# Output gate of a recurrent attention layer: loaded and passed through the sigmoid in two portions, with fewer filler matmuls at the start

## The diff under test

The first four tiles' gate (a third) is loaded and passed through the sigmoid at the start. The other two loads are issued after the exponential that closes the preparation, and their two sigmoids run in the third tile (`t == 2`), after the exponentials for the fourth tile, with the exponential's table loaded again behind them. VectorE waits for the portion that a tile needs, at that tile. The filler matmuls at the last two places before the first tile go from 6 and 4 to 3 and 1.

```diff
-START_WARM = (2, 5, 6, 4)
+START_WARM = (2, 5, 3, 1)
...
             act.dma_start(i96[:], gate_rows(i_gate)).then_inc(gates_in, 16)
-            for c in range(3):
+
+            def load_ogate(c):
                 act.dma_start(sig_o[:, 4 * c:4 * c + 4, :], o_gate[:, 4 * c:4 * c + 4, :]).then_inc(ogate_in[c], 16)
-            for c in range(3):
+
+            def open_gate(c):
                 act.wait_ge(ogate_in[c], 16)
                 act.activation(sig_o[:, 4 * c:4 * c + 4, :], sig_o[:, 4 * c:4 * c + 4, :], ACT.Sigmoid).then_inc(sig_ready, 1)
+
+            load_ogate(0)
+            open_gate(0)
             act.preload_act_table_set("natural_log_exp_and_others")
             act.wait_ge(m_ready, 1)
             act.wait_ge(col_copied, 1)
             act.activation(r96[:], m96[:], ACT.Exp, bias=m_col[:], scale=-1.0).then_inc(r_exp, 1)
+            for c in range(1, 3):
+                load_ogate(c)
...
                 if t + 1 < TILES:
                     exps_of(t + 1)
                     piece_lead(t + 1)
+                if t == 2:
+                    for c in range(1, 3):
+                        open_gate(c)
+                    act.preload_act_table_set("natural_log_exp_and_others")
...
                 if not is0(t):
                     dve.wait_ge(x_turned, t)
+                dve.wait_ge(sig_ready, t // 4 + 1)
                 dve.tensor_tensor(heads(xtile), heads(y_sb)[:, :, 0:HD],
                                   sig_o[:, bass.ds(t, 1), :].rearrange("p a (h n) -> p (a h) n", h=HEADS),
                                   ALU.mult).then_inc(gated, 1)
...
             dve.wait_ge(a_ready, 2)
-            dve.wait_ge(sig_ready, 3)
```

## What the kernel has to compute

```python
# attention, for each batch (2) and head (8), over S = 768 steps, head size 40
m_new  = max(f_gate[t] + m, i_gate[t])
f_stab = exp(f_gate[t] + m - m_new);  i_stab = exp(i_gate[t] - m_new)
C = f_stab * C + i_stab * outer(v[t], k[t]);  n = f_stab * n + i_stab * k[t]
y[t] = sigmoid(o_gate[t]) * (C @ q[t]) / max(abs(n . q[t]), 1)
# x: 1536 tokens x 320
h = x @ w_in                       # 320 x 2048
x = (h * tanh(softplus(h))) @ w_out
e = argmax(x @ w_gate)             # 8 experts
out = gate(x, e) * sigmoid(x @ w_output_gate)[e] * (relu(x @ w1[e]) @ w2[e])
```

## The kernel as it stood

| what | value |
|---|---|
| runs of the kernel | 509.03, 512.45, 519.76 us (median 512.45) |
| the profiled execution's own time | 510.89 us |
| its span in the profile | 509.2 us |
| mean granted TensorE clock, share of full speed | 0.954 |
| busy: TensorE / VectorE / ScalarE / GpSimd | 444.3 / 294.4 / 229.8 / 243.9 us |
| chain that ended last, by engine | TensorE 77%, VectorE 8%, issue 4%, GpSimd 4%, DMA 3% |
| 0 to 12.70 us | TensorE busy 3.82, ScalarE 4.84 us, DMA share 0.78, 240 GB/s |
| 12.70 to 25.50 us | TensorE busy 11.78, ScalarE 8.07 us, DMA share 0.66, 172 GB/s |

### Profiler output for the unedited kernel

The page is one execution under the profiler, slowest core; times in us unless marked ns, Lnnn a source line. Parts: engine busy times, 40 slices in busy tenths (PEclk is TensorE's granted clock), DMA queues, the critical chain, the costliest instruction groups (busy, mean ns, idle before and its releaser), DMA issues.

```text
span 509.2 us, 9799 instructions
## 1 busy us (share of the span) xinstructions
PE 444.3 (87%) x2902; PEld 408.8 (80%) x2903; DVE 294.4 (58%) x669; ACT 229.8 (45%) x502; POOL 243.9 (48%) x260
## 2 busy tenths in 40 slices
PE   3999899879999999999999670089999999999993
PEld 1588788779989998999899660058989898989893
DVE  4488888689986677667766826223333334343431
ACT  3655554378875676666656412222222323232310
POOL 3566866112222112111211635665978888987601
PEclk9999999979999999999999975579999999999999
DMA  7666767712210000000000114852445445542200
GB/s 240 173 183 169 202 177 226 187 41 79 68 43 1 1 2 0 0 0 0 0 0 0 41 43 147 239 179 68 150 142 169 126 143 131 164 127 96 89 9 0
DMA packets 39721, 49.08 MB, mean 96 GB/s; under 512 B 16012, under 2 KB 32784, under 8 KB 39696
## 3 DMA queue, kind: packets, MB, share of 16 engines
q1 hardware_dynamic: 34932, 39.68, 27.4%
q10 hardware_dynamic: 3276, 5.15, 3.4%
q0 software_dynamic: 1488, 3.95, 2.1%
HBM read 41.59 MB, written 8.22 MB: 98 GB/s over the span
## 4 chain that ended last, share of the span: by engine, by line
PE 77%; DVE 8%; issue 4%; POOL 4%; DMA 3%; SPq 2%; ACT 1%; DVEq 0%; POOLq 0%; ACTq 0%
PE ps L1214 18%; PE ps L1216 17%; PE ps L1215 17%; PE ps L1155 3%; PE ps L1368 3%; POOL scattered L529 3%; PE ps L1097 3%; PE ps L1162 2%; SPq L389 2%; PE ps L1230 2%; PE ps L1228 2%; PE ps L1341 2%; PE ps L1343 2%; PE ps L1255 2%; DMA qT_sb<-qT 1%
## 5 line engine op out<-in xcount | busy, mean ns | idle before, releaser
L441 POOL TENSOR_TENSOR wts<-stage,wts 128x1024 fp32r<-128x1024 f32 (+3 forms) x48 | 106.3, 2215 | 18.9 <-DVE xtile L862 15.9
L498 POOL TENSOR_SCALAR u_buf<-u_buf 128x384 f32<-128x384 f32 x64 | 34.9, 545 | 150.0 <-ACT u_buf L628 149.7
L1214 PE MATMUL ps<-wts,g_hi 128*128 128x320 f32 x192 | 61.5, 320 | 13.8 <-DVE g_lo L911 10.7
L894 DVE SCALAR_TENSOR_TENSOR n_buf<-u_buf 128x384 f32<-128x384 f32 x64 | 35.6, 556 | 46.9 <-POOL u_buf L498 46.9
L1216 PE MATMUL ps<-wts,g_lo 128*128 128x320 f32 x192 | 60.8, 317 | 0.0
L1215 PE MATMUL ps<-wts,g_hi 128*128 128x320 f32 x192 | 60.6, 316 | 0.0
L628 ACT ACTIVATE u_buf<-ps 128x384 f32<-128x384 f32 x64 | 31.3, 489 | 55.2 <-PE ps L1230 55.2
L1214 PEld LDWEIGHTS ps<-wts,g_hi 128*128 128x128 f32 x192 | 37.5, 195 | 15.6 <-DVE g_lo L911 11.5
L1214 PE MATMUL ps<-wts,hT 128*128 x152 | 48.5, 319 | 1.7 <-DVE hT L1059 1.7
L721 ACT ACTIVATE hT<-ps 128x512 fp32r<-128x512 f32 x38 | 20.7, 596 | 61.8 <-PE ps L1368 61.8
L1097 PE MATMUL ps<-mask_neg,ident_b 128*128 128x512 bf16 x59 | 22.4, 449 | 29.3 <-DMA scattered<-x,pos 25.1
(11 more groups left out here) (203 smaller groups left out, 1119.1 us busy)
## 6 DMA issues: line engine op xcount, KB each, us to landing
stage<-w SPq DMA_DIRECT2D x16, 512.0 KB
stage<-w SPq DMA_DIRECT2D x16, 480.0 KB
stage<-w SPq DMA_DIRECT2D x16, 256.0 KB
scattered<-pad_rows SPq DMA_DIRECT2D x19, 161.0 KB, 3.9
xs<-scattered ACTq DMA_DIRECT2D x19, 161.0 KB, 2.3
stage<-w SPq DMA_DIRECT2D x8, 320.0 KB
stage<-w_out SPq DMA_DIRECT2D x5, 480.0 KB
stage<-w_in SPq DMA_DIRECT2D x4, 512.0 KB
```

Source lines behind the costliest of these rows:

```text
L441: pool.tensor_tensor(lo[:], src[0:rows], hi[0:rows].bitcast(F32), ALU.subtract).then_inc(piece_lo, 1)
L498: pool.tensor_scalar(u_buf[b][:], u_buf[b][:], E20, 0.0, ALU.min, ALU.max).then_inc(c_done, 1)
L894: dve.scalar_tensor_tensor(out=n_buf[b][:], in0=u_buf[b][:], scalar=2.0, in1=u_buf[b][:], op0=ALU.add, op1=ALU.mult).then_inc(n_done, 1)
L1214: pe.matmul(out, lhs[0], rhs[0], start=first, stop=False)
```

## A guess before measuring

Bound: a latency-bound attention loop of 6.45 us a tile, opened by the q load. Terms -3.3 - 0.4 + 1.9 + 0.3 = -1.5 us, from 512.45 to about 511 us; predicted 510.5 us, range 505.5 to 515 us.

## Measured

The edit cost 5.0% of the run time.

The changed kernel takes 537.69 us (median of 6 runs, 536.51 to 567.08), the kernel before, run beside it, 516.54 us (median of 6 runs, 509.03 to 525.18). The ratio is 1.0495 with a 95% interval of 1.0426 to 1.0563: about 5% slower.

The account below looks back on a forecast made before the run.

Parts of the forecast that it names:

- The step that failed: Ahead of the first tile: the six fillers cut were mostly hidden behind the first exponentials, giving about 0.4 us.
- The rival: First tile or two: fewer fillers leave TensorE at half clock, ending about 515 us; chance 0.03 (slower by over 2%).
- The early start: Before the first tile: moving two thirds of the gate lets q land 2 to 4 us earlier, counted as 3.3 us.
- the prediction's own caveat: Before the first tile: the row-maxima transfer, issued at 7.33 us, and the first weight piece then become limits.
- The late sigmoids: Third tile: two sigmoids and two table loads take 5.1 us, so about 1.9 us goes back onto the chain.

## Afterwards

### Why the prediction was wrong

**The main cause.** TensorE ran through a long part of the attention at its lower level, 1.2 GHz, and the main cause that the runs show is the cut of six filler matmuls ahead of the first tile. In the profiled execution a tile took up to 11.5 us in place of 6.45 us, and the attention ended 31.6 us later. Three comparisons show the part of the cut. In two kernels that differ in these fillers alone (both with the gate in portions and with four more fillers in every tile) the medians are 519.22 us with them and 551.76 us without them, with no overlap in six runs each; the fastest runs are 515.6 and 523.2 us. With the gate in portions but the fillers put back, the two fastest of four runs took 521.2 and 521.7 us, 1.5% above the kernel before beside them where the whole change stood 4.95% above it, and the first tiles of the profiled one were fast. With the fillers cut alone and the gate as before, three of four runs took 529 to 540 us, beside 513 to 528 us for the kernel before on that chip; the fourth took 518.8 us. So the cut makes a slow entry into the tiles more likely; it does not bring it each time, and the fillers do not prevent it each time.

**The step that failed.** The prediction priced the fillers as work: "mostly hidden behind the first exponentials; they give about 0.4 us". As work they are small: six at 0.24 us each are about 1.5 us, an estimate from the trace before. What they also did was to keep TensorE occupied right up to the first tile, and that term was put at nothing in the sum. In place of a gain of 0.4 us the runs showed a loss: between the two kernels that differ in these fillers alone, 7.5 us by the fastest runs and 32.5 us by the medians. The profile before shows how close it was (TensorE's timeline):

```profile
13.25 2.21 PE L1097 MATMUL ps<-mask_neg,ident_b 128*128 128x512 bf16 x5
...
17.02 1.46 PE L1097 MATMUL ps<-mask_neg,ident_b 128*128 128x512 bf16 x6
```

A filler took 0.44 us at 13 to 15 us and 0.24 us at 17 us, so TensorE became fast only some 5 us ahead of the first tile's products at 20.9 us, and the fillers of which six were cut stood in just that time. Where TensorE had not become fast by then, or had fallen again, they could still raise it: with the gate in portions and the fillers put back, the granted clock was 0.50 at 17 to 18 us, during the six fillers, and 1.00 at 19 to 20 us, while with three in their place, in the changed kernel, the matmuls stayed long until 44 us. The Trainium skill (TensorE: Matmul & The Clock Gate, What's actually happening) says that the lower clock is the default state and activity releases it. The traces agree on the two levels, 0.63 and 0.38 us for a filler, and add that in one run 14.00 of 14.00 busy us in a stretch of slow tiles did not release it.

**The rival was the right one, and too small.** It was named as "TensorE stays at half its clock through the first tile or two", with 515 us, about 4 us above the sum, and only 0.03 was left for slower by over 2%. The mechanism is what happened; its size is what failed. The slow state lasted to 44, 69, 69 and 99 us in the four profiled kernels with the cut, and a tile of 6.45 us lost about 5 us, as nearly the whole chain of a slow tile is TensorE work. In the changed kernel's own profile a second slow stretch followed from 68 to 115 us and cost 20.8 us of the 31.6.

**The early start.** Forecast: 3.3 us won, because the load of q stood on the chain. Measured: 0.54 us. The q load did land earlier (the wait for it ended at 8.0 us in place of 10.7 us), but the prediction's own caveat, that the small transfer of row maxima would become the limit, took nearly all of it: that transfer was issued from 7.3 us on and landed at 14.5 us, while the two late gate loads (issued at 7.2 us) and the first weight piece (9.1 us) were on their way. Whether any of them slowed it was not tested. With the gate in portions and the fillers put back the first exponentials started at 14.49 us, 1.43 us earlier than before; TensorE was at its lower level again from about 15.5 to 19 us, and the first tile ended at 24.48 us in place of 24.61 us, 0.13 us earlier.

**The late sigmoids.** Forecast: 1.9 us back in the third and fourth tiles. Right in kind: the tile was longer by 0.44 us in the changed kernel's trace, and by 1.43 us (7.88 against 6.45) where the tiles in front of it were fast, with the start fillers put back. In that trace TensorE fell to its lower level right behind it, and the next three tiles took 9.7 us more than before; whether the late sigmoids caused that fall is not shown. The forecast of 510.5 us stood half a microsecond below the prediction's own sum of about 511 us, which matters little beside the loss.

**What stays open.** Why TensorE falls in the middle of the tiles in one execution and not in another. In the changed kernel it fell at 68 us, behind a stretch in which TensorE was busy 1.17 of 2.00 us; before, the stretch at the same tile showed 1.19 of 2.00 us and no fall. The runs of the kernel before scatter from 509 to 529 us, and the slower ones mostly have a lower mean granted clock (0.954 at 513 us, 0.935 at 518 to 520 us, 0.912 at 529 us), so such falls are part of it too. How much of the 20.8 us of the second stretch the change owns is therefore not settled. Nor is it settled how the two halves of the change add up in the kernel as it was changed: by their fastest runs the gate alone stood 1.5% above the kernel before beside it and the cut alone 1.0% (518.8 against 513.4 us, one run), both together 4.95%, and the whole change was not run beside them.

### What to carry to other kernels

A filler matmul is not priced by its own time. Before cutting one, read in the trace when the matmuls turn from their long to their short form, and ask what TensorE will run on if that moment moves past the start of a latency-bound loop: there, half a clock costs almost half of the throughput in every pass (11.5 us in place of 6.45 us here), and a loop made of many short matmuls may take long to lift itself out. And when a large transfer is moved off the chain, look for the small one that was issued behind it; it may be the next limit, as the 6.26 us for the row maxima were here.

### What the hardware showed that was not expected

- The granted-clock row is not the whole truth. It read 1.00 from the start of the program while matmuls took their long form to 44 us in the changed kernel, and to 99 us in the change with four fillers more in each tile; that kernel's mean clock is listed as 0.96 at 550.9 us, higher than the 0.932 of its run of 526.1 us. In these traces the length of a known matmul tells the level; the row agrees with it only after its first recorded change. The Trainium skill (TensorE: Matmul & The Clock Gate, Seeing it yourself) calls the clock's trace events unreliable. The rows of 1.00 beside long matmuls are in line with that.
- A TensorE without any idle time in the profile stayed at 1.2 GHz through four stretches of 14 us in a row (26 to 82 us, 14.00 busy of 14.00 in each) in the change with four fillers more in each tile, and from 99 us on the same loop kept 2.4 GHz to its last tile. Both states of the loop can last for many tiles, though not for good (it left the lower one at 99 us there, and at 44 us in the changed kernel, which fell back at 68 us), so the time of the kernel depends on the state in which the loop is entered.
